# Attention and two feed-forward layers in one kernel: the x product placed behind the next kv product, and the last w_out block ahead of the next tile

**Profiler page.** The page is one execution under the profiler, slowest core; times in us unless marked ns, Lnnn a source line. Parts: engine busy times, 40 slices in busy tenths (PEclk is TensorE's granted clock), DMA queues, the critical chain, the costliest instruction groups (busy, mean ns, idle before and its releaser), DMA issues.

```text
span 843.2 us, 11683 instructions
## 1 busy us (share of the span) xinstructions
PE 836.1 (99%) x4490; PEld 714.1 (85%) x4490; DVE 369.7 (44%) x739; ACT 350.7 (42%) x704; POOL 307.9 (37%) x272
## 2 busy tenths in 40 slices
PE   8999999999999999999999999999999999999998
PEld 7777777777787789999998888888888888999997
DVE  5586786657766653233243223322242223223222
ACT  4867665445545443344665223222232223223222
POOL 4987733333323222223878222222222222222221
PEclk9999999999999999999999999999999999999999
DMA  9983202222111200003441000100010001001001
GB/s 189 247 240 62 43 1 43 43 43 43 26 32 29 43 1 2 1 1 86 128 133 56 1 0 1 51 0 1 1 51 0 1 1 51 0 1 38 1 1 37
DMA packets 83831, 36.40 MB, mean 43 GB/s; under 512 B 73152, under 2 KB 73408, under 8 KB 83776
## 3 DMA queue, kind: packets, MB, share of 16 engines
q1 hardware_dynamic: 82512, 35.26, 16.6%
q10 hardware_dynamic: 1264, 0.41, 0.2%
HBM read 30.93 MB, written 4.72 MB: 42 GB/s over the span
## 4 chain that ended last, share of the span: by engine, by line
PE 95%; DVE 2%; SPq 1%; DMA 1%; issue 1%; POOL 0%; ACT 0%; ACTq 0%; DVEq 0%
PE h L1088 30%; PE y L1123 16%; PE y L1106 16%; PE h L1093 15%; PE y L1127 8%; PE y L1110 7%; PE u L1038 1%; PE u L1055 1%; PE h L1073 1%; PE u L1073 1%; DMA early<-in_q_dram 1%; PE y L1047 0%; SPq L330 0%; DVE g_hi L880 0%; SPq L341 0%
## 5 line engine op out<-in xcount | busy, mean ns | idle before, releaser
L475 POOL TENSOR_TENSOR g_lo<-fold,g_hi 128x512 fp32r<-128x512 f32 (+1 forms) x159 | 188.0, 1182 | 474.5 <-DVE fold L893 282.9
L1088 PE MATMUL h<-x_hi,w_hi 128*128 128x512 f32 (+1 forms) x464 | 170.5, 367 | 0.3 <-ACT x_hi L588 0.3
L1088 PE MATMUL h<-x_hi,w_lo 128*128 128x512 f32 (+1 forms) x464 | 170.6, 368 | 0.0
L890 DVE SCALAR_TENSOR_TENSOR g_hi<-fold,h 128x512 fp32r<-128x512 f32 (+1 forms) x80 | 50.8, 635 | 267.7 <-PE y L1127 233.6
L615 ACT ACTIVATE fold<-h 128x512 f32<-128x512 f32 (+1 forms) x80 | 44.4, 555 | 260.7 <-PE h L1093 260.7
L880 DVE SCALAR_TENSOR_TENSOR g_hi<-h,fold 128x512 fp32r<-128x512 f32 (+1 forms) x78 | 49.5, 635 | 152.3 <-PE y L1110 121.4
L1093 PE MATMUL h<-x_lo,w_hi 128*128 128x512 f32 (+1 forms) x464 | 113.7, 366 | 0.0
L1088 PEld LDWEIGHTS h<-x_hi,w_hi 128*128 128x128 f32 x464 | 87.1, 188 | 12.7 <-ACT x_hi L588 0.7
L1088 PEld LDWEIGHTS h<-x_hi,w_lo 128*128 128x128 f32 x464 | 87.1, 188 | 11.5
L1093 PEld LDWEIGHTS h<-x_lo,w_hi 128*128 128x128 f32 x464 | 85.0, 188 | 10.6
L1106 PE MATMUL y<-g_hi,w_hi 128*128 128x512 f32 (+1 forms) x240 | 90.3, 376 | 0.0
(11 more groups left out here) (150 smaller groups left out, 1245.7 us busy)
## 6 DMA issues: line engine op xcount, KB each, us to landing
w_raw<-in_moe_w_in_dram SPq DMA_DIRECT2D x24, 256.0 KB, 4.2
w_raw<-in_moe_w_out_dram SPq DMA_DIRECT2D x24, 256.0 KB, 3.9
out_dram<-ubuf SPq DMA_DIRECT2D x17, 256.0 KB, 2.4
ubuf<-in_q_dram SPq DMA_DIRECT2D x40, 72.0 KB, 2.4
ubuf<-in_k_dram SPq DMA_DIRECT2D x20, 128.0 KB, 2.5
ubuf<-in_v_dram SPq DMA_DIRECT2D x20, 128.0 KB, 2.6
early<-in_moe_w_in_dram SPq DMA_DIRECT2D x8, 256.0 KB, 4.0
early<-in_moe_w_out_dram SPq DMA_DIRECT2D x8, 256.0 KB, 4.3
```

Source lines behind the costliest of these rows:

```text
L475: nc.gpsimd.tensor_tensor(g_lo[:, n % 2, 0:t], fold[:, n % 2, 0:t], g_hi[:, n % 2, 0:t].bitcast(F32), ALU.subtract).then_inc(glo_done, 1)
L890: nc.vector.scalar_tensor_tensor(out=g_hi[:, n % 2, 0:t], in0=a, scalar=-1.0, in1=h, op0=ALU.add, op1=ALU.max).then_inc(ghi_done, 1)
L1088: nc.tensor.matmul(hidden_bank(n)[:, 0:t], w(f // 4, kk)[:, f_cols(f)], x_hi[:, kk, 0:t], start=(kk == 0 and w is w_in_hi), stop=False)
```

**Timings so far.**

| what | value |
|---|---|
| time, median of 3 runs | 845.53 us (845.12 to 845.63) |
| the profiled execution: its time, its span | 844.95 us, 843.2 us |
| TensorE matmul (PE) busy | 836.1 us, 99% |
| VectorE (DVE) busy | 369.7 us, 44% |
| ScalarE (ACT) busy | 350.7 us, 42% |
| GpSimd (POOL) busy | 307.9 us, 37% |
| chain that ended last: TensorE | 95% |
| granted TensorE clock | 1.0 |

**Reference program.**

```python
def _attn_ref(q, k, v):
    q_s = np.exp(q - np.max(q, axis=-1, keepdims=True))
    q_s = q_s / (np.sum(q_s, axis=-1, keepdims=True) + 1e-09)
    k_s = np.exp(k - np.max(k, axis=2, keepdims=True))
    k_s = k_s / (np.sum(k_s, axis=2, keepdims=True) + 1e-09)
    kv = np.einsum('bhsd,bhse->bhde', k_s, v)
    return np.einsum('bhsd,bhde->bhse', q_s, kv)

x = attn_out.transpose(0, 2, 1, 3).reshape(B * S, H * D)
h = x @ w_in;   g = np.maximum(h, 0) + np.log1p(np.exp(-np.abs(h)));         y = g @ w_out
h = y @ w_in2;  g = np.where(h > 0, h, np.exp(np.minimum(h, 0)) - 1);        out = g @ w_out2
```

**Modification.** The x product of unit `u` goes directly behind the kv product of unit `u + 1`, for the nine units that do not end a batch. For units 7, 11 and 15 it goes behind a w_out block at step 4. The last w_out block of tiles 0, 1 and 2 goes ahead of the first hidden block of the next tile. On ScalarE and VectorE the copies of x follow to the new place; VectorE does the kv normalisation and the transpose of q behind the softplus of the block instead of ahead of it; in tiles 0 to 2 the splits of the next tile's x come behind the softplus of the last block; the maximum of k uses another buffer for units above 4, and the sum of the two kv parts waits for the x product and x copies of the unit before. GpSimd's two operations of a unit come a few lines later in the same block.

```diff
+        def closes(u):
+            return u % PAIRS == PAIRS - 1
+        def x_behind(n):
+            return [u for u in UNIT_AT if not closes(u) and UNIT_AT[u + 1] + 3 == n]
+        def x_alone(n):
+            return [u for u in UNIT_AT if closes(u) and UNIT_AT[u] + 4 == n]
...
                     last = makes_next(g)
-                    if f == FB - 1 and g < 2 * TILES - 1:
+                    if f == FB - 1 and g < 2 * TILES - 1 and not last:
...
                     if f == FB - 1 and last:
-                        if UNIT_AT[last] + 4 == n + 1:
-                            x_copy(last)
+                        act.wait_ge(xT_done, act_copied(last - 1))
+                        act.wait_ge(xT_dve, dve_copied(last - 1))
+                        for kk in range(KB - 1):
+                            split_high(g + 1, kk)
+                        x_copy(last)
...
             def kv_add(u):
                 dve.wait_ge(prod_done, u + 1)
+                dve.wait_ge(x_done, x_count(u - 1))
+                if u > PAIRS:
+                    dve.wait_ge(xT_done, act_copied(u - 1))
...
                         if step == 3:
                             q2_factors(u)
-                            kv_normalise(u)
-                            q2_turn(u)
...
                     (softplus if g < TILES else elu)(n, size(g))
...
                     for u, step in working(n):
-                        if step == 4 and f > 0:
-                            x_copy(u)
-                    for u, step in working(n):
                         if step == 0:
                             q2_half_max(u)
-                            if not at_end(u):
-                                k_maximum(u)
+                    for u in x_behind(n):
+                        x_copy(u)
+                    for u, step in working(n):
+                        if step == 3:
+                            kv_normalise(u)
+                            q2_turn(u)
+                    for u, step in working(n):
+                        if step == 0 and not at_end(u):
+                            k_maximum(u)
...
                     if f < FB:
                         hidden(g, f)
-                    if f == 0:
+                    if f == 0 and not makes_next(g - 1):
                         (down if g <= TILES else down_out)(g - 1, FB - 1)
-                    for u, step in working(g * FB + f):
-                        if step == 4 and 0 < f < FB:
-                            x_product(u)
...
-                    for u, step in working(g * FB + f):
-                        if step == 3 and f < FB:
-                            kv_product(u)
+                    if f < FB:
+                        for u, step in working(g * FB + f):
+                            if step == 3:
+                                kv_product(u)
+                        for u in x_behind(g * FB + f):
+                            x_product(u)
                     if f >= 2:
                         (down if g < TILES else down_out)(g, f - 2)
-                    for u, step in working(g * FB + f):
-                        if step == 4 and f == FB:
+                    if f > 0:
+                        for u in x_alone(g * FB + f):
                             x_product(u)
+                    if f == FB and makes_next(g):
+                        down(g, FB - 1)
```

More of the change, by code:

```diff
@@ L303, in working, with x_made_by @@
         def working(n):
-            return [(u, n - at) for u, at in UNIT_AT.items() if 0 <= n - at <= 4]
+            return [(u, n - at) for u, at in UNIT_AT.items() if 0 <= n - at <= 3]
+        def closes(u):
[4 more added lines that the diff above has]
+            return [u for u in UNIT_AT if closes(u) and UNIT_AT[u] + 4 == n]
+        def x_made_by(u):
+            return u - 1 if u % PAIRS == 0 else u - 2
         def at_end(u):
@@ L506, in _ @@
                             w_low(0, i)
+                    for u, step in working(g * FB + f):
+                        if step == 1:
+                            q2_subtract(u)
+                        if step == 3:
+                            q2_multiply(u)
                     if g == TILES - 1:
@@ L662, in _ @@
                             evacuated(act, g + 1)
[L663 to L666, removed]
+                        for kk in range(KB):
                             split_high(g + 1, kk)
@@ L727, in k_maximum_whole @@
                 dve.wait_ge(kmax_done, n + 1)
-                dve.wait_ge(x_done, x_count(u - 1))
-                nc.vector.transpose(qT[:, 0:P], k_max[:]).then_inc(kflip_done, 1)
+                dve.wait_ge(x_done, PAIRS if u == PAIRS else PAIRS + 1)
+                turned = (qT if u == PAIRS else leftT[:].rearrange("p g t -> p (g t)"))[:, 0:P]
+                nc.vector.transpose(turned, k_max[:]).then_inc(kflip_done, 1)
                 dve.wait_ge(kflip_done, n + 1)
-                nc.vector.reduce_max(k_part[:, 0, :], qT[:, 0:P].rearrange("p (b i) -> p b i", b=4),
+                nc.vector.reduce_max(k_part[:, 0, :], turned.rearrange("p (b i) -> p b i", b=4),
                                      AX.X).then_inc(kpart_done, 1)
@@ L751, in k_maximum_row @@
                 if u > PAIRS:
-                    dve.wait_ge(xT_done, act_copied(u - 1))
+                    dve.wait_ge(xT_done, act_copied(x_made_by(u)))
                 nc.vector.transpose(max_row(u).rearrange("p (b i) -> p b i", b=4),
@@ L943, in _ @@
                     last = makes_next(g)
-                    if f == FB - 1 and g < 2 * TILES - 1:
-                        for kk in range(KB - 1 if last else KB):
+                    if f == FB - 1 and g < 2 * TILES - 1 and not last:
+                        for kk in range(KB):
                             split_low(g + 1, kk)
@@ L950, in _ @@
                     for u, step in working(n):
-                        if step == 4 and f > 0:
-                            x_copy(u)
-                    for u, step in working(n):
                         if step == 0:
                             q2_half_max(u)
-                            if not at_end(u):
-                                k_maximum(u)
+                    for u in x_behind(n):
+                        x_copy(u)
+                    for u, step in working(n):
[5 more added lines that the diff above has]
+                            k_maximum(u)
                     if f == FB - 1 and last:
-                        if UNIT_AT[last] + 4 == n + 1:
-                            x_copy(last)
+                        for kk in range(KB - 1):
+                            split_low(g + 1, kk)
+                        x_copy(last)
                         split_low(g + 1, KB - 1)
```

**Effect.** Run time stayed within half a per cent, up by 0.47%.

The changed kernel took 849.79 us (median of 5 executions, 847.63 to 850.2) against 845.12 us (844.44 to 845.63) of the kernel before on the same chip: a ratio of 1.0047, 95% interval 1.0032 to 1.0062. It is slower, by 4.7 us. The profiled execution is the fastest of the five (847.63 us, span 845.8 us); its mean granted clock is 0.999, while three of the others show 0.997 to 0.998 and 849.8 us or more. So this trace does not hold all of the loss; the trace of a later, typical execution, further down, holds more of it.

The account below looks back on a forecast made before the run. The prediction took TensorE, busy for 99% of the span, to bound the kernel. Its terms summed as 845.5 - 2.3 - 0.3 + 2.7 + 0.3 = 845.9 us, range 843.4 to 848.0 us.

Parts of the forecast that it names:

- no change that counts: Whole kernel: 845.9 us; chance 0.49 of staying within 0.2%, 0.25 of over 0.2% faster, 0.26 of slower.
- Batch 1's last x product may wait a little for VectorE's transpose: On TensorE, batch 1's last x product waits for the transpose, now behind the softplus: 0.3 us lost, an estimate.
- Nine x products placed behind kv products: On TensorE, x directly behind kv costs about 0.6 us instead of 0.88: 9 x 0.26 = 2.3 us gained.
- Three waits for the hidden bank: At three tile starts, hidden block 2 waits for VectorE to finish with block 0's bank: about 0.9 us each, 2.7 lost.
- The wait for the high part of x (x_hi) that goes: Before a hidden block, the one wait for x_hi goes, covered by the last w_out block: 0.3 us gained.
- the forecast's terms for the tile starts: At the tile starts: 2.7 us lost waiting for the hidden bank, 0.3 us gained from the x_hi wait.
- The strongest way to slower: VectorE falls behind in units three blocks apart; TensorE waits about 0.5 us in each of five units: 848.4 us.

**Why the prediction was wrong.**

The forecast was 845.9 us, no change that counts, within 843.4 to 848.0 us; the kernel took 849.8 us against 845.1 us before. The terms of the forecast were the right ones, but one of them, put at 0.3 us, was worth about 4.

The main cause of the slower time: the x product of unit 7 (the last pair of heads of batch 1) waits for VectorE. The change put the kv normalisation and the transpose of q behind the softplus of the block. That softplus itself waits 2.1 us until the w_out block of two blocks before has released its buffer, so the two come late: the transpose begins 8.6 us after the unit's kv product has begun, where it was 2.7 us before, and the x product stands just two w_out blocks behind that kv product. With these two operations of this one unit, and the x copy of the unit before that they hang on, put ahead of the softplus, and nothing else changed, the kernel took 845.8 us: 4.0 us less, so that all but 0.8 us of the 4.7 us loss were gone. The new order at the tile starts loses as much (4.3 us, below), but the nine merged products pay for most of that.

- **The step that failed** was "Batch 1's last x product may wait a little for VectorE's transpose: 0.3 us". Measured were 2.6 us (the w_out block ahead of the x product, with the wait, 5.40 us; without the wait 2.81). The forecast named the right wait and gave its length as an estimate without a working; what it leaves out is that the softplus ahead of the transpose waits 2.12 us for TensorE. Without these the wait would have been about 0.4 us (an estimate: 2.51 - 2.12), near the forecast. A second price was not in it at all: in a typical execution the granted clock fell behind this wait, and the next w_out block took 4.34 us and not 2.86. The trace shows these 1.5 us. A run that filled the wait with matmuls whose results are not used kept the clock at 1.0 but still took 849.5 us, so how much of the median the clock makes stays open.
- **Nine x products placed behind kv products, forecast 2.3 us gained.** The mechanism was right and the size low: 0.40 us each, 3.6 us by the trace, and 3.5 us between two kernels that both have the w_out block ahead of the next tile, one with the x products standing alone (849.3 us), the other with them merged and unit 7 mended (845.8 us). The forecast took x behind kv as about 0.6 us, which leaves 0.28 us a unit and not the 0.26 it used; it costs 0.48 us, since it overlaps the end of the kv product.
- **Three waits for the hidden bank, forecast 2.7 us lost.** Right: hidden blocks write two banks by turns, and with three of them in a row the third waits until VectorE has read the first, 0.91, 0.91 and 0.96 us from start to start.
- **Missed at the same place:** two tiles have a kv product behind the third hidden block, and it now comes before the exponentials of k are done, 0.9 us more each. The wait for the high part of x (x_hi) that goes was worth 0.6 us from start to start, not the 0.3 us that the idle time shows. The early w_out block put alone into the kernel before made it 4.3 us slower (849.33 against 845.03 us), where the forecast's terms for the tile starts come to 2.4 us.
- **The sum.** Counted in the traces, 2.6 us at unit 7, 2.8 us at the hidden bank and 1.8 us at the kv products, less 0.6 us for x_hi and 3.6 us for the merged products, make 3.0 us; the first traced execution, whose clock did not fall, was 2.7 us slower than that of the kernel before (847.63 against 844.95 us). With the 1.5 us of the clock it is 4.5 us, near the 4.7 us between the medians. With unit 7 mended the kernel measured 0.8 us above the one before (845.82 against 845.03 us; its interval touches no change). That the forecast's "no change" holds without unit 7's wait is in part luck: it had the loss at the tile starts 1.9 us too small and the gain of the merged products 1.3 us too small.
- **The strongest way to slower** named in the forecast, VectorE falling behind, was the right engine in the wrong place: not 0.5 us in each of five units, but once, in unit 7, whose x product stands only two w_out blocks behind its kv product. The time it gave, 848.4 us, lay above the forecast's own upper bound of 848.0 us.

The three parts hang together: with the last w_out block of the three tiles put back behind the next hidden block, and nothing else changed, the kernel still took 849.0 us. Its later splits of x then kept the first hidden blocks waiting (4.1 us in three waits), as the trace has it, and unit 7's wait was still there.

**What to carry to other kernels.**

When an operation moves behind another on an in-order engine, look not at that other's duration but at what it waits for: here a 0.7 us operation held the queue for 2.1 us until another engine freed a buffer. Check the tightest consumer and not the typical one; in eleven of twelve units the x product waited for nothing, the twelfth cost 4.0 us. An operation that comes later also starts later what waits for its buffer: the loads of q behind the moved transpose made VectorE wait at seven places, 10.1 us in all, though no time of TensorE hung on it in the first trace. And a block that is moved from between two others may have been covering the latency behind the first: with three hidden blocks in a row on two banks, each of three tile starts lost 0.9 us.

**What the runs showed of the hardware.**

Behind one idle stretch of TensorE of 2.5 us and the small 64x64 matmuls that followed it, the granted clock fell towards half speed for some microseconds: a mean of 0.59 from 120 to 124 us, 1.5 us lost. It did not happen in each execution: the first trace has the same wait and a granted clock of 1.0. With the last w_out block of the three tiles put back, the idle stretch was followed by another wait of TensorE, for x_hi, and the clock stayed down for longer, at half speed (1.2 GHz) from 124 to 128 us. These are stretches of that trace, the slowest execution of its kernel; the granted clock is third from the end:

```profile
120.00:124.00 4.00, 3.48 (x16) 2.12 (x9) 3.16 (x8) 2.22 (x7) 0.00 (x0) 0.64 0.01 2
124.00:128.00 4.00, 4.00 (x11) 3.05 (x10) 1.63 (x11) 1.86 (x3) 1.16 (x1) 0.50 0.00 0
```

An idle stretch of this length is not enough by itself: at the start of tile 2 the same trace has a wait of 2.56 us inside a hidden block of 128x128 matmuls, and the granted clock from 216 to 224 us is 1.00. What makes the difference stays open.
